# Attention front end: two score units in a row, then turns, hash and V product; three statements moved in the Fourier part

## What was changed

The attention loop works on even steps only. At each TensorE makes S of two units, i+2 and i+3, then the turns of units i and i+1, the hash product if there is one, and the V product of the two units before. ScalarE's and VectorE's statements are put in the order of that. In the Fourier part the zero sums of the second batch come after five `add_mixed` instead of three, `variances(0)` after the first `lo_seq` of the second batch, `inverse_deviations(0)` and ScalarE's `deviations(0)` later too; and GpSimd's low parts of W1 from the fourth chunk on wait until the first three tiles of `un` are normed.

```diff
--- before.py
+++ after.py
@@ -36,10 +36,10 @@
 
 UNITS = T * NH
 PAIRS = UNITS // 2
-S_LEAD, EXP_LEAD = 4, 3
+S_LEAD = 2
 FIRST = -5
 HASH_1 = 2
-FIRST_BANKS = {("first", 0): 4, ("first", 1): 6, ("s", 2): 4, ("s", 3): 6}
+FIRST_BANKS = {("first", 0): 4, ("first", 1): 6, ("s", 2): 6}
 RING = 2
 QW = 2 * P
 T_BANK, PV_BANK = 4, 7
@@ -55,8 +55,9 @@
 
     uses = []
     for i in range(FIRST, UNITS):
-        if 0 <= i + S_LEAD < UNITS and ("s", i + S_LEAD) not in FIRST_BANKS:
-            uses.append(("s", i + S_LEAD))
+        for u in (i + S_LEAD, i + S_LEAD + 1):
+            if i % 2 == 0 and 0 <= u < UNITS and ("s", u) not in FIRST_BANKS:
+                uses.append(("s", u))
         if hash_at(i) is not None:
             uses.append(("hash", hash_at(i)))
     return uses
@@ -634,6 +635,8 @@
             def lo_w1(chunk):
 
                 at_ = slice(chunk * WCH, (chunk + 1) * WCH)
+                if chunk == 3:
+                    pool.wait_ge(un_ready, HT)
                 pool.wait_ge(w1_hi_ready, chunk + 1)
                 pool.tensor_tensor(w1_lo[:, at_], w1_raw[:, at_], bits(w1_hi[:, at_]), ALU.subtract).then_inc(w1_split, 1)
 
@@ -780,14 +783,19 @@
                     sigmoids(0)
                     for m in range(CT - 1):
                         hi_gv(0, m)
-                if i % 2 == 0 and 0 <= i - 4 < UNITS:
-                    other_half((i - 4) // 2)
-                if 0 <= i + EXP_LEAD < UNITS:
-                    exps(i + EXP_LEAD)
-                if i % 2 == 0 and 0 <= i < UNITS:
-                    take_turned(i // 2, 0)
-                if i % 2 == 1 and 0 <= i < UNITS:
-                    take_turned(i // 2, 2)
+                if i == UNITS + 2:
+                    other_half(PAIRS - 1)
+                if i % 2 == 0:
+                    if 0 <= i + S_LEAD < UNITS:
+                        exps(i + S_LEAD)
+                    if 0 <= i < UNITS:
+                        take_turned(i // 2, 0)
+                    if 0 <= i + S_LEAD < UNITS:
+                        exps(i + S_LEAD + 1)
+                    if 2 <= i < UNITS:
+                        other_half(i // 2 - 1)
+                    if 0 <= i < UNITS:
+                        take_turned(i // 2, 2)
                 if i % (2 * T) == 8 and 1 < pair + 2 < NPAIR:
                     hi_qk(2 * (pair + 2))
                 if i % (2 * T) == 10 and 1 < pair + 2 < NPAIR:
@@ -914,9 +922,9 @@
             for t in range(HT):
                 copy_u(0, t)
             hi_seq(1, 0)
-            deviations(0)
             hi_seq(1, 1)
             hi_zero(1)
+            deviations(0)
             hi_seq(1, 2)
             hi_seq(1, 3)
             for chunk in range(3, 9):
@@ -1076,12 +1084,15 @@
                         convolve(NPAIR - 2, tap)
                     for m in range(CT):
                         gate_value(0, m)
-                if i % 2 == 0 and 0 <= i - 4 < UNITS:
-                    take_sums((i - 4) // 2)
-                if 0 <= i + S_LEAD < UNITS:
-                    maximum(i + S_LEAD)
-                if i % 2 == 0 and 0 <= i < UNITS:
-                    take_turned(i // 2)
+                if i % 2 == 0:
+                    if 0 <= i + S_LEAD < UNITS:
+                        maximum(i + S_LEAD)
+                    if 0 <= i - 4 < UNITS:
+                        take_sums((i - 4) // 2)
+                    if 0 <= i + S_LEAD < UNITS:
+                        maximum(i + S_LEAD + 1)
+                    if 0 <= i < UNITS:
+                        take_turned(i // 2)
                 if i in (1, 2):
                     hi_qk(i + 1)
                 if hash_at(i) is not None:
@@ -1228,16 +1239,16 @@
             add_mixed(0, 1)
             fold_tile(1, 4)
             fold_tile(1, 5)
-            add_mixed(0, 2)
+            for t in range(2, T - 1):
+                add_mixed(0, t)
             fold_zero(1)
-            for t in range(3, T):
-                add_mixed(0, t)
+            add_mixed(0, T - 1)
+            lo_seq(1, 0)
             variances(0)
-            lo_seq(1, 0)
             lo_seq(1, 1)
-            inverse_deviations(0)
             lo_zero(1)
             lo_seq(1, 2)
+            inverse_deviations(0)
             lo_seq(1, 3)
             for t in range(HT):
                 normed(0, t)
@@ -1290,7 +1301,7 @@
 
             def ring_free(kind, i):
 
-                if (kind, i) == ("s", 3):
+                if (kind, i) == ("s", 2):
                     pe.wait_ge(bits_ready, 1)
                 at = RING_AT.get((kind, i), 0) - RING
                 if at < 0:
@@ -1351,8 +1362,8 @@
                 for b in range(3):
                     if g == 0 and b == 0:
                         pe.wait_ge(ident_loaded, 16)
-                    if g == 0 and b != 1:
-                        pe.wait_ge(probs_ready, 3 + b // 2)
+                    if g == 0 and b == 2:
+                        pe.wait_ge(probs_ready, 3)
                     if g > 0 and b == 0:
                         pe.wait_ge(pt_ready, 2 * g - 1)
                     if g > 0 and b == 1:
@@ -1405,17 +1416,20 @@
             hash_first(0)
             hash_first(1)
             for i in range(FIRST, UNITS):
+                if i % 2 == 1:
+                    continue
                 if 0 <= i + S_LEAD < UNITS:
                     scores(i + S_LEAD)
-                if i % 2 == 0 and 0 <= i:
+                    scores(i + S_LEAD + 1)
+                if 0 <= i:
                     turn_probs(i // 2)
                 if hash_at(i) is not None:
                     hash_pair(hash_at(i))
-                if i == UNITS - 1:
+                if i == UNITS - 2:
                     pe.wait_ge(wa_split, NH)
                     values(0, 0, range(0, 1))
-                if i % 2 == 1 and 0 <= i - 3:
-                    weigh_v((i - 3) // 2)
+                if 2 <= i:
+                    weigh_v(i // 2 - 1)
 
             def output(b, k):
```

## The computation

```python
# attention on q, k, v: (2, 8, 768, 64); proj: (64, 6)
mask = q_bucket[:, :, :, None] == k_bucket[:, :, None, :]   # sign bits of q @ proj, k @ proj
scores = np.where(mask, scale * q @ k.T, -1e9)
attn = np.exp(scores - scores.max(-1)); attn /= attn.sum(-1) + 1e-9
x = (attn @ v)                                 # to (2, 768, 512)
# gated layer
gate = sigmoid(causal_conv(x, conv_w))         # 5 taps
y = (gate * (x @ w_val)) @ w_out
# Fourier mixing, norm, feed-forward
u = y + real(fft(fft(y, axis=1), axis=2))
un = (u - mean) / sqrt(var + 1e-6)
out = u + maximum(un @ w_ch1, 0) @ w_ch2       # 512 -> 2048 -> 512
```

## Where the time went without the edit

| what | value |
|---|---|
| time, three runs | 634.61 us (633.61 to 636.26) |
| profiled execution: time / span | 634.23 us / 632.4 us |
| busy over the span | PE 608.1, DVE 346.3, ACT 301.1, POOL 188.2 us |
| 100 to 150 us (attention), of 50 us | PE 48.88, DVE 40.50, ACT 41.81, POOL 26.04 |
| 330 to 370 us (Fourier part), of 40 us | PE 35.97, DVE 34.90, ACT 20.07, POOL 28.29 |
| 450 to 630 us (feed-forward), of 180 us | PE 179.01, DVE 37.75, ACT 26.05 |
| row maximum (L995) / exponential (L723), mean | 956 ns / 901 ns, 96 of each |
| copy of turned probabilities on ACT (L731), mean | 591 ns, 96 of them |
| granted TensorE clock, 50 us to the end | 1.00 |

### Its profile

How to read it: one execution, slowest core, us unless ns; L and a number is a source line. 1 busy time by engine, 2 the same in 40 slices (tenths; PEclk the granted TensorE clock), 3 DMA queues, 4 the chain that set the end, 5 groups by cost and what they waited for, 6 DMA issues and landing times.

```text
span 632.4 us, 10104 instructions
## 1 busy us (share of the span) xinstructions
PE 608.1 (96%) x3712; PEld 515.5 (82%) x3712; DVE 346.3 (55%) x559; ACT 301.1 (48%) x579; POOL 188.2 (30%) x197
## 2 busy tenths in 40 slices
PE   5979999999999999999999899999999999999997
PEld 3767777777677788888989799899999999999996
DVE  6746787878788795799458874221321232121112
ACT  5758879797888786644446432311121121111100
POOL 0624344254546381265164953310000000000000
PEclk9979999999999999999999999999999999999999
DMA  8936465756474413000141700000000100010001
GB/s 207 238 105 171 122 189 139 197 136 196 123 193 122 121 35 135 0 1 1 49 153 67 259 11 0 1 18 33 0 0 0 50 0 0 0 50 1 1 1 50
DMA packets 26601, 50.16 MB, mean 79 GB/s; under 512 B 6016, under 2 KB 10368, under 8 KB 26560
## 3 DMA queue, kind: packets, MB, share of 16 engines
q1 hardware_dynamic: 26480, 49.43, 27.5%
q10 hardware_dynamic: 80, 0.20, 0.1%
HBM read 24.99 MB, written 3.19 MB: 45 GB/s over the span
## 4 chain that ended last, share of the span: by engine, by line
PE 73%; DVE 10%; ACT 6%; issue 6%; DMA 3%; SPq 2%; POOL 1%; ACTq 0%; DVEq 0%; POOLq 0%
PE psum L1287 58%; PE psum L1381 6%; PE psum L1364 6%; ACT probs L723 3%; DMA a2k<-hash_bits 2%; DVE x_lo L1042 1%; ACT qk_raw L693 1%; PE psum L1326 1%; DVE gate L1034 1%; DMA a1q<-qk_hi 1%; DVE neg_max L995 1%; DVE fold L1102 1%; DMA qk_raw<-in_qk 1%; DVE g_lo L1055 1%; DVE un L1193 1%
## 5 line engine op out<-in xcount | busy, mean ns | idle before, releaser
L1256 DVE SCALAR_TENSOR_TENSOR h_lo<-psum,h_hi 128x384 fp32r<-128x384 f32 x64 | 35.7, 558 | 170.2 <-ACT h_hi L936 170.2
L936 ACT ACTIVATE h_hi<-psum 128x384 fp32r<-128x384 f32 x64 | 31.5, 491 | 177.9 <-PE psum L1287 177.9
L995 DVE TENSOR_REDUCE neg_max<-psum 128x1 f32<-128x770 f32 x96 | 91.4, 956 | 16.4 <-PE psum L1287 14.1
L723 ACT ACTIVATE probs<-psum,neg_max 128x768 f32<-128x768 f32 x96 | 86.4, 901 | 12.7 <-PE psum L1364 6.1
L1287 PE MATMUL psum<-unt_hi,w_hi 128*128 (+1 forms) x256 | 87.0, 340 | 0.6 <-DVE unt_lo L1201 0.6
L1287 PE MATMUL psum<-unt_lo,w_hi 128*128 (+1 forms) x256 | 86.2, 337 | 0.0
L1287 PE MATMUL psum<-unt_hi,w_lo 128*128 (+1 forms) x256 | 85.9, 336 | 0.0
L1287 PE MATMUL psum<-a1k,a1q 128*128 128x384 f32 x192 | 75.1, 391 | 10.2 <-DMA a2k<-hash_bits 4.7
L1287 PE MATMUL psum<-w_lo,h_hi 128*128 128x512 f32 x192 | 75.9, 395 | 0.0
L1287 PE MATMUL psum<-w_hi,h_lo 128*128 128x512 f32 x192 | 75.8, 395 | 0.0
L1287 PE MATMUL psum<-w_hi,h_hi 128*128 128x512 f32 x192 | 74.6, 389 | 0.0
(11 more groups left out here) (133 smaller groups left out, 1052.1 us busy)
## 6 DMA issues: line engine op xcount, KB each, us to landing
w_raw<-in_w SPq DMA_DIRECT2D x8, 1024.0 KB, 7.6
qk_raw<-in_qk SPq DMA_DIRECT2D x16, 384.0 KB, 5.0
a1k<-qk_hi SPq DMA_DIRECT2D x31, 192.0 KB, 3.3
a2q<-qk_hi SPq DMA_DIRECT2D x16, 192.0 KB, 3.5
a2k<-qk_lo SPq DMA_DIRECT2D x16, 192.0 KB, 3.8
v<-in_v SPq DMA_DIRECT2D x16, 192.0 KB, 4.7
rec_b<-rec_dram SPq DMA_DIRECT2D x16, 192.0 KB, 3.8
out<-y SPq DMA_DIRECT2D x12, 256.0 KB, 2.1
```

The lines of the kernel that those rows point to most:

```text
L723: act.activation(halves(probs[u % PBUF][:, :]), ring("s", u), ACT.Exp, bias=neg_max[:, col:col + 1], accum_out=den[:, col:col + 1]).then_i ...
L936: act.activation(h_hi[:, (j % 2) * HALF:(j % 2 + 1) * HALF], psum[:, j % 2, 0:HALF], ACT.Relu).then_inc(h_hi_ready, 1)
L995: dve.tensor_reduce(neg_max[:, col:col + 1], psum[:, bank:bank + 2, 0:HALF + 1], AX.XY, ALU.max, negate=True).then_inc(max_done, 1)
L1256: dve.scalar_tensor_tensor(h_lo[:, half], psum[:, j % 2, 0:HALF], 0.0, bits(h_hi[:, half]), ALU.max, ALU.subtract).then_inc(h_lo_ready, 1)
```

## Expected

TensorE was taken to bound the kernel nearly everywhere. Loop gain and loss about cancel, some 2 us of the start's wait is filled, and the Fourier part gives 2 to 2.5 us: 629 us predicted, range 618 to 638.

## Timing with the edit

New time over old: 0.9904, so faster.

The changed kernel took 628.12 us (median; 627.25 to 629.94), the kernel before 634.23 us beside it (633.61 to 636.26): a ratio of 0.9904, 95% interval 0.9887 to 0.9921, 1% faster.

The account below looks back on a forecast made before the run.

Parts of the forecast that it names:

- a change of kind on TensorE is saved, 0.1 to 0.15 us in each two units, 5 to 7 us in all: Attention loop: S of two units in a row avoids switching matmul kind on TensorE, winning 5 to 7 us over 48 turns.
- twelve units lose 2.1 us where ScalarE prepares q and k, against 1 before: Attention loop: passes over next q and k no longer fit the second unit's slack, costing some 7 us in all.
- the start fills some 2 us of the wait of 3.5 us: Attention start: turns and a V product come before S of the second head, filling some 2 us of its 3.5 us wait.
- the wait behind the zero sums and most of that behind the norm go, 2 to 2.5 us: Fourier part: the 1.50 us wait for an addition and most of 0.99 us after the norm go, together 2 to 2.5 us.

## Looking back

### Why the prediction was right, and which of its steps were not

The prediction was 629 us and faster, by a shorter start and two waits fewer in the Fourier part, with a loop that comes out even. Measured were 628.12 us beside 634.23, ratio 0.9904. The prediction's steps add up to about 630 us (634.6, less 2 at the start and 2 to 2.5 in the Fourier part), so 1 us of the forecast stood on no step. That the loop came out nearly even was luck, since both of its terms were wrong.

**The main cause is two things: a wait at the start of the attention, and waits in the Fourier part. The pace of the loop gives little.** The larger half is the new attention order: alone it took 630.6 us beside 633.36 (ratio 0.9951). Counted where both orders have done the same work, the start, up to the ninth of the 48 turns (a turn is the transposes of two units' probabilities), took 56.7 to 58.3 us in four profiles with the new order and 59.4 and 58.5 in two with the old one; the loop behind it took 202.9 to 203.6 us with the new order and 203.6 to 204.4 with the old one, in four profiles each, 0.7 us apart in the mean. In the old order TensorE ran out of work at 34 us and waited until 37.57 us for the third head's hash bits, which its scores S need; the new order asks for S of that head one turn and one V product later (those take 2.85 us), at 39.82 us, and the bits had landed at 38.3. What this wait costs is shown by the old order with those bits issued 5.4 us earlier: the wait was gone, only these two transfers had moved, and it took 630.36 us beside 633.75 (ratio 0.9948), as fast as the new order alone. That the new order gains by this wait and not in other ways is argued from the profiles; no run gave it the early bits as well.

The other half is the Fourier part: alone it took 631.68 us beside 633.36 (ratio 0.9969), and waits of TensorE went there, above all those for an addition (1.50 us) and for the turned tiles of the norm (1.1 and 0.6 us). The two ratios multiply to 0.992, which their intervals don't tell from 0.9904.

**Step "a change of kind on TensorE is saved, 0.1 to 0.15 us in each two units, 5 to 7 us in all": wrong.** Two units took 4.37 us after and 4.38 before. S of two units got 0.18 us shorter in a row (1.52 us, from 0.81 and 0.89), and the turns 0.18 us longer (1.41 from 1.23), where a V product stands behind them now and S stood before; in the old order too, the turns with a hash product behind them took 1.41. I had counted the steps that go and not priced the one that comes.

**Step "twelve units lose 2.1 us where ScalarE prepares q and k, against 1 before": wrong too, in sign.** Where nothing else disturbed, twelve units took 28.21 us after and 28.58 before: the passes cost 0.4 us over plain turns, against 0.7 before, and TensorE's waits for exponentials at S went from 3.6 us in eight places to none. What ate this is a wait that the prediction did not have, the V product for VectorE's sums: 4.9 us in nine places, 1.2 of them in the start. The two wrong steps were forecast to cancel, and the loop did come out nearly even (203.8 us before and 203.6 after, for the same work), but for other reasons. Why the sums came late in some heads and not in others stays open; no run took that wait away.

**Step "the start fills some 2 us of the wait of 3.5 us": right in the net, not in its parts.** For the same work the start was 2.1 us shorter in the profile of the change and 2.7, 1.5 and 1.1 in three more with the same attention order; one with the old order was 0.9 shorter too, so these are good to about 1 us. The wait went whole, not in part, and the new order has gaps of its own: 2.85 us ahead of the first hash product in the loop, with a granted clock of 0.50 from 22.5 to 25.2 us behind it, and 1.2 us for VectorE's sums (2.4 and 2.7 in two of the other profiles). It was the third head that waited; I had written the second. The clock has a part in the old order as well: after the wait the granted clock was 0.50 (1.2 GHz) from 37.5 to 42.9 us, and one S matmul took 0.52 us instead of 0.34. In another execution with the same wait of 3.50 us it was 0.68 over that stretch. With the bits ahead in the old order there was neither the wait nor the lower clock, and the start took 54.6 us by the same count.

**Step "the wait behind the zero sums and most of that behind the norm go, 2 to 2.5 us": right in size, and right by cause for the first wait; the second was another wait than I named, and a return was missed.** In the stretch itself 3.6 us went (94.0 to 90.4). With the zero sums put back in the old place the wait of 1.50 us came back. With GpSimd's wait taken out, two of the norm's three tiles took 1.52 us again instead of 0.54, and the stretch 2.0 us more; but what came back were waits for the turned tiles of the norm (1.1 and 0.7 us), and only 0.35 us of the 0.99 us wait that I had put down to the norm. And 1.7 us returned in the feed-forward part (275.1 to 276.8), all of it gone again without GpSimd's wait: GpSimd's low parts, put off, now run back to back beside the variances of the second batch, where one VectorE operation on six columns took 4.52 us instead of 0.17, and the wait for `h_lo` (0.79 us) came behind a string of four such operations of 1.2 us each. Net that is 1.9 us in the profile; the Fourier part alone measured 1.7 us. GpSimd's wait by itself is worth 0.3 us by the profiles, less than the times resolve. The long operation is not the whole of the return: in the two other kernels with GpSimd's wait it took 0.75 us and the three behind it 1.2 each, 4.4 us for the four instead of 5.0; there the wait for `h_lo` was 0.2 us and the feed-forward part 276.2, 1.1 us above the 275.1 before.

The Trainium skill ("SBUF — State Buffer", "SBUF: two separate sides") says that a VectorE operation with two SBUF inputs and a GpSimd operation that reads SBUF take a shared pair of ports under an exclusive lock: whichever starts first has it for the whole instruction, and the other blocks. That VectorE blocked, the trace agrees: the 4.52 us operation ended at 362.22 us and GpSimd's last low part of the four at 362.20. The GpSimd instruction that ran when VectorE's began ended at 358.45, though, and three more of 1.28 us went ahead: a wait can last over several instructions in a row. Why it did here, and not in the two kernels where the operation took 0.75 us, stays open.

### What to carry to other kernels

When a reorder of a software pipeline pays, look first at its start: an order that asks for late data later may gain mostly by filling one wait, and here issuing those two transfers earlier gave as much for a line of code. Price the change of kind that a new order brings as well as those that it removes. Work that is moved away from one neighbour meets another: look at what runs beside it at the new place.

### What the runs showed of the hardware that I had not expected

- A VectorE operation of 128 x 6 elements, 0.17 us alone, took 4.52 us beside four GpSimd operations of 1.28 us that followed one another without a gap. In other places of these kernels the same kind of operation took 0.7 to 1.2 us beside them.
- TensorE came out of a wait of 3.5 us at a granted clock of 0.50 for 5.4 us in one execution, while the same stretch after the same wait showed 0.68 in another.
- SyncE needed 10.7 to 10.8 us from the first transfer of a head's rows to that of its hash bits, and the bits landed 6.7 us after their own issue, which set the wait at the start; issuing the hash product two units earlier made the kernel 1% slower (639.36 us, ratio 1.0099), since that row of transfers began 3.3 us later.
